# Attention ahead of two expert layers: zero products in two groups, query loads on ScalarE's queue, key transposes in one step

## The chip, the core and the metric

The program runs on one core of one Trainium2 chip. Its engines are TensorE (PE in the profile, its weight loads PEld), VectorE (DVE), ScalarE (ACT), GpSimd (POOL) and SyncE (SP, which only issues DMAs here). The metric is the device time of one execution in microseconds; lower is better.

## The reference

```python
k_p = k.reshape(B, H, Sp, pool, D).mean(axis=3)      # B, H, S, D = 8, 8, 576, 64; pool 8, Sp 72
v_p = v.reshape(B, H, Sp, pool, D).mean(axis=3)
scores = scale * np.matmul(q, k_p.transpose(0, 1, 3, 2))
scores = scores - np.max(scores, axis=-1, keepdims=True)
attn = np.exp(scores)
attn = attn / (np.sum(attn, axis=-1, keepdims=True) + 1e-09)
x = matmul(attn, v_p), as 4608 tokens of 512
x = moe(x)     # noisy gate, the two best of 8 experts: relu(x @ w1[e]) @ w2[e], weighted
x = moe2(x)    # the best of 8 experts, weighted by softmax and by a second sigmoid gate
```

All is in fp32. The change touches the attention part alone.

## The kernel before, in words

The kernel writes every engine's program by hand, with semaphores between them; nothing reorders it. Attention goes through 36 tiles of 128 queries, all 8 heads at once. A pair of batches has nine tiles (`PR`): four of the even batch, one "tail" tile with the last 64 queries of both, four of the odd batch. `first(b)` is the first tile of batch b and `final(b)` the last that reads its K and V.

Every engine runs a loop over i from -4 to 35, and in step i works on several tiles at once. TensorE (`_`, L1037, the loop at L1081) does, in this order: transposes of `prob` of tile i+1 into `psT`; scores of tile i+3 into `psS`; transposes of the queries of tile i+4 into `psQ`; one step for K and V of a coming batch in `psX`; products with V of tile i+1 into `psO`. ScalarE copies `psT` to `pT` (L593), `psQ` to `qT` (L598), does the K/V step's copy, and makes `prob` (Exp, L609) of tile i+3; some steps end with a store of `xa` to DRAM (L622). VectorE does `den`, `rec`, `lgh`, `xa`, `lg2` of tile i (L728 to L750), then `mx` and `diff` of tile i+3 (L756, L759). TensorE may overwrite `psO` with tile i+1 only after VectorE's `xa` and `lgh` of tile i.

`keep_warm` (L1044) issues zero products, whose results nobody reads: one ahead of the transposes of `prob`, two ahead of the scores, one ahead of and one amid the products with V. During the first three steps there are six more.

K and V are pooled by trees of sums. K: the first sum is GpSimd's (L421), the next and the two `kp` sums are VectorE's (`keys`, L706) at the end of step `first(b) - 6`. The transposes of `kp` come in two halves, in steps `first(b) - 5` and `first(b) - 4` (L1119), each followed by ScalarE's copy to `kd` (`keys_out`). V: all sums are GpSimd's (L427 to L437), for b > 1 the one into `vp` after the last tile that reads the same buffer; `values` (step `first(b) - 3`) and `gated` (step `first(b) - 2`) prepare the rest. For batch 0 VectorE makes the V sums in step -3 (L762), after `diff` of tile 0.

SyncE issues all loads in one order (L335 to L359). From batch 2 on that is K, the query tails (even batches), queries, V. K and V wait until the first sum of batch b-2 has read the buffer; queries and tails wait until TensorE has transposed the tiles that use it (`qt_done`). Gates and noise stand between the first loads. After attention a routing part and the two expert layers follow, whose first weights SyncE loads behind the last V.

Of the kernel before, what the change touches and what calls it, by code (L numbers as in the profile page):

```python
# [15 lines left out]
PRIMED = 1  # L16
# [9 lines left out]
E, F = 8, 1024  # L26
# [28 lines left out]
def moe_kernel(nc, q, k, v, w_gate, w_noise, noise, w1a, w2a, w_gate2, w_out2, w1b, w2b, out):  # L55
# [3 lines left out]
    with ExitStack() as ctx:  # L59
# [247 lines left out]
        def _(sp):  # L307
# [20 lines left out]
            def tails_in(pair):  # L328
                if pair:
                    sp.wait_ge(qt_done, PR * (pair - 1) + RQ + 1 + PRIMED)  # L330
                for a in range(2):
                    sp.dma_start(qtail[a * HP:(a + 1) * HP],
                                 q[2 * pair + a, :, RQ * P:S].rearrange("h p d -> p h d")).then_inc(tail_loaded, 16)
# [3 lines left out]
            for m, g, o in ((0, w_gate, 0), (0, w_noise, E), (1, w_gate2, 0), (1, w_out2, E)):  # L337
                sp.dma_start(gates[:, m, :, o:o + E],
                             g.rearrange("(c p) e -> p c e", p=P)).then_inc(gates_loaded, 16)
# [5 lines left out]
            nz_of = nz[:].rearrange("p (g j) e -> p g j e", j=PR)  # L345
            noise_of = noise.rearrange("(g a s) e -> g a s e", a=2, s=S)
            for a in range(2):
                j = a * (RQ + 1)
                for g in range(B // 2):
                    sp.dma_start(nz_of[:, g, j:j + RQ, :], noise_of[g, a, 0:RQ * P, :]  # L350
                                 .rearrange("(p r) e -> p r e", r=RQ)).then_inc(noise_loaded, 16)
                sp.dma_start(nz_of[a * HP:(a + 1) * HP, :, RQ, :], noise_of[:, a, RQ * P:S, :]
                             .rearrange("g p e -> p g e")).then_inc(noise_loaded, 16)
# [200 lines left out]
        def _(act):  # L554
# [6 lines left out]
            act.wait_ge(gates_loaded, 64)  # L561
            act.wait_ge(consts_pool, CONSTS)
            for a in range(2):
                rows = slice(a * HP, (a + 1) * HP)
                act.copy(gbd[rows, :, a * 2 * E:(a + 1) * 2 * E], gates[rows, 0, :, :]).then_inc(gbd_ready, 1)
# [20 lines left out]

            keys_out(0, 0)
            keys_out(0, 1)
            for i in range(-4, NA):
                if tile(i + 1):  # L590
                    act.wait_ge(pt_done, i + 2 + PRIMED)
                    act.wait_ge(pv_done, i + 1 + PRIMED)
                    act.copy(pT[:], psT[0:SP, :, :].rearrange("p a n -> p (a n)")).then_inc(pT_ready, 1)  # L593
                if tile(i + 4):
                    act.wait_ge(qt_done, i + 5 + PRIMED)
                    if i + 4 >= 2:
                        act.wait_ge(s_done, i + 3 + PRIMED)
                    act.copy(qT[:, i % 2].rearrange("p c t -> p (c t)"), psQ[:, 0, :]).then_inc(qT_ready, 1)  # L598
                for b in range(B):
                    if b and i in (first(b) - 5, first(b) - 4):  # L600
                        keys_out(b, i - first(b) + 5)
                    if i == (first(b) - 3):
                        values_out(b)
                    if i == (first(b) - 2):
                        gated_out(b)
                if tile(i + 3):
# [3 lines left out]
                                   scale=SCORE_SCALE).then_inc(prob_ready, 1)  # L610
                if tile(i) and xa_full(i):
# [84 lines left out]
        def _(dve):  # L696
# [20 lines left out]
            keys(0)  # L717
            stored = [16] * XB
            for i in range(-4, NA):
# [42 lines left out]
                if i == -3:  # L762
                    dve.wait_ge(v_loaded[0], 16)
                    halves(vsum[:], vraw[:, 0], 4 * D, v0_sum1)
                    dve.wait_ge(v0_sum1, 1)
                    halves(vsum[:, :, 0:2 * D], vsum, 2 * D, v0_sum2)
                    dve.wait_ge(v0_sum2, 1)
                    halves(vp[:, 0, :, 0:D], vsum, D, v0_ready)
                    halves(vps[:].rearrange("p (h d) -> p h d", d=D), vsum, D, v0_ready)
                for b in range(1, B):  # L770
                    if i == first(b) - 6:
# [265 lines left out]
        def _(pe):  # L1037
# [43 lines left out]
            for i in range(-4, NA):  # L1081
                if tile(i + 1):
                    pe.wait_ge(prob_ready, i + 2 + PRIMED)
                    pe.wait_ge(pT_ready, i + 1 + PRIMED)
                    keep_warm(1, psT[:, 0, :])
# [4 lines left out]
                if tile(i + 3):  # L1090
# [5 lines left out]
                    keep_warm(2, psS[:, 1, :])  # L1096
# [30 lines left out]
                if tile(i + 1):  # L1127
                    pe.wait_ge(xa_ready, i + 1 + PRIMED)
                    pe.wait_ge(lgh_done, i + 1 + PRIMED)
                    keep_warm(1, psO[:, 0, :])  # L1130
# [10 lines left out]
                    t.then_inc(pv_done, 1)  # L1141

# [156 lines left out]
```

## Time and profile before

| | us |
|---|---|
| median of 3 runs | 1996.71 |
| lowest, highest | 1995.63, 1999.14 |
| the profiled execution's own time | 1986.52 |
| its span, first to last instruction | 1984.5 |
| TensorE busy, VectorE, ScalarE, GpSimd | 1863.9, 607.7, 470.7, 897.2 |

The profile is of one execution. The last product of attention starts at 234.95 us of the span; routing follows to about 320 us, then the expert layers, where TensorE is busy nearly all the time. The times of a row are its start and its length in us; the bracket behind a row gives the engine's idle time just before it and what ended it.

### The profile page before, as it was taken

What the parts mean: (1) busy time and instruction counts of PE and PEld (TensorE: products, weight loads), DVE (VectorE), ACT (ScalarE), POOL (GpSimd) and SP (SyncE); (2) the same over time, 40 slices, a digit from 0 to 9 for tenths busy, and PEclk for the clock granted to TensorE, in tenths of its full rate; (3) what the DMA queues carried; (4) which work ended last, traced back from release to release, by engine and by line L of the source; (5) the groups of instructions that cost most, each with busy time, mean ns of one, the idle gap of its engine ahead of it and who ended that gap; (6) DMA issues with size and microseconds to landing.
All of it is one profiled execution on the core that took longest, in us unless ns stands there. A gap on an engine that the chain in (4) does not pass through costs nothing.

```text
span 1984.5 us, 40398 instructions
## 1 busy us (share of the span) xinstructions
PE 1863.9 (94%) x11639; PEld 1503.3 (76%) x11640; DVE 607.7 (31%) x1296; ACT 470.7 (24%) x812; POOL 897.2 (45%) x839
## 2 busy tenths in 40 slices
PE   7998757999999999999999999998699996999997
PEld 4766535888888888888888888865688885888886
DVE  4677694222222222222222222204422221222221
ACT  2544301222222222222222222222022221222221
POOL 3655525536282542725427272160267637616310
PEclk8999978999999999999999999999699998999999
DMA  8866812324252332523325242162033323313100
GB/s 172 223 168 182 290 42 64 85 63 106 41 128 39 86 87 39 129 41 85 85 39 125 40 111 52 22 208 79 17 98 122 105 78 113 117 41 96 44 32 7
DMA packets 100664, 183.49 MB, mean 92 GB/s; under 512 B 19260, under 2 KB 27452, under 8 KB 100608
## 3 DMA queue, kind: packets, MB, share of 16 engines
q1 hardware_dynamic: 67808, 105.09, 18.5%
q0 software_dynamic: 24672, 58.75, 14.3%
q10 hardware_dynamic: 8128, 18.88, 2.8%
q8 instruction: 38, 0.62, 0.1%
q14 instruction: 18, 0.15, 0.0%
HBM read 137.05 MB, written 51.12 MB: 95 GB/s over the span
## 4 chain that ended last, share of the span: by engine, by line
PE 89%; DVE 6%; issue 3%; DMA 1%; ACT 1%; POOL 0%; ACTq 0%; POOLq 0%; DVEq 0%
PE psS L1179 11%; PE psQ L1179 11%; PE psS L1181 11%; PE psQ L1181 11%; PE psS L1180 11%; PE psQ L1180 11%; PE psT L1206 5%; PE psX L1170 3%; PE psO L1139 2%; PE psT L1087 1%; PE psO L1046 1%; PE psS L1101 1%; PE psO L1243 1%; PE psS L1156 1%; DVE oh_hi L793 1%
## 5 line engine op out<-in xcount | busy, mean ns | idle before, releaser
L1179 PE MATMUL psS<-W,xh 128*128 x976 | 393.6, 403 | 22.4 <-POOL W L449 16.6
L1179 PE MATMUL psQ<-W,hh 128*128 x976 | 393.3, 403 | 3.6 <-DVE hl L942 3.6
L1181 PE MATMUL psS<-W,xl 128*128 x976 | 384.0, 393 | 0.0
L1180 PE MATMUL psS<-W,xh 128*128 x976 | 383.4, 393 | 0.0
L1181 PE MATMUL psQ<-W,hl 128*128 x976 | 382.8, 392 | 0.0
L1180 PE MATMUL psQ<-W,hh 128*128 x976 | 380.9, 390 | 0.0
L507 POOL DMA_INDIRECT x<-y,scol x79 | 126.0, 1595 | 511.0 <-issue 259.5
L942 DVE TENSOR_TENSOR hl<-psT,hh 128x512 fp32r<-128x512 f32 x244 | 157.2, 686 | 633.4 <-ACT hh L656 633.4
L449 POOL TENSOR_TENSOR W<-raw,W 128x512 f32 x256 | 329.5, 1297 | 0.0
L642 ACT ACTIVATE y<-psQ,w_all 128x512 f32<-128x512 f32 x122 | 83.9, 688 | 616.6 <-PE psQ L1181 616.6
L1179 PEld LDWEIGHTS psS<-W,xh 128*128 128x128 f32 x976 | 185.3, 190 | 58.8 <-issue 23.9
L1181 PEld LDWEIGHTS psQ<-W,hl 128*128 128x128 f32 x976 | 183.5, 188 | 41.0
L1181 PEld LDWEIGHTS psS<-W,xl 128*128 128x128 f32 x976 | 184.8, 189 | 39.2
L1179 PEld LDWEIGHTS psQ<-W,hh 128*128 128x128 f32 x976 | 183.7, 188 | 38.6 <-issue 4.1
L1180 PEld LDWEIGHTS psS<-W,xh 128*128 128x128 f32 x976 | 185.5, 190 | 35.5
L1180 PEld LDWEIGHTS psQ<-W,hh 128*128 128x128 f32 x976 | 184.3, 189 | 35.6
L637 ACT CAST xh<-psX 128x512 fp32r<-128x512 f32 x122 | 71.6, 587 | 426.5 <-PE psX L1170 426.5
L497 POOL DMA_INDIRECT xg<-x,gcol x122 | 127.0, 1041 | 84.6 <-issue 45.0
L453 POOL CAST W<-raw 128x512 f32 x256 | 153.8, 617 | 14.5 <-issue 7.4
L512 POOL DMA_INDIRECT out_dram<-y,scol x43 | 43.9, 1020 | 247.1 <-ACT y L642 244.2
L927 DVE COPY scol<-idx_all 128x1 int32 (+1 forms) x122 | 18.7, 154 | 404.3 <-DMA x<-y,scol 324.4
L648 ACT ACTIVATE h<-psS 128x512 f32<-128x512 f32 x122 | 73.1, 599 | 258.4 <-PE psS L1181 258.4
(182 smaller groups left out, 1893.7 us busy)
## 6 DMA issues: line engine op xcount, KB each, us to landing
raw<-in_moe_w_dram SPq DMA_DIRECT2D x256, 256.0 KB, 2.7
kraw<-in_k_dram SPq DMA_DIRECT2D x8, 1152.0 KB
vraw<-in_v_dram SPq DMA_DIRECT2D x8, 1152.0 KB
x<-zeros SPq DMA_DIRECT2D x36, 256.0 KB, 3.1
x2t<-x ACTq DMA_DIRECT2D x36, 256.0 KB, 4.1
qb<-in_q_dram SPq DMA_DIRECT2D x8, 1024.0 KB, 10.5
x<-xa ACTq DMA_DIRECT2D x16, 512.0 KB, 4.3
xg<-x,gcol POOLq DMA_INDIRECT x122, 4.1
```

Source lines behind the costliest of these rows:

```text
L449: pool.tensor_tensor(lo, raw[:, j, :], high(j), ALU.subtract).then_inc(chunks_split, 1)
L453: pool.tensor_copy(high(j), raw[:, j, :]).then_inc(split_hi, 1)
L497: pool.indirect_dma_start(xg[:, par, :], None, table, ROWS(ap=gcol[:, par:par + 1], axis=0), bounds_check=bound_x, oob_is_err=False).then_ ...
L507: pool.indirect_dma_start(x2, ROWS(ap=scol[:, par:par + 1], axis=0), y[:, par, :], None, bounds_check=bound_y, oob_is_err=True, compute_op ...
L637: act.copy(xh[:], psX[:, 0, :]).then_inc(xh_ready, 1)
L642: act.activation(y[:, par, :], psQ[:, 0, :], ACT.Copy, scale=w_all[:, bass.ds(t, 1)]).then_inc(y_ready, 1)
L648: act.activation(h[:, 0:512], psS[:, 0, :], ACT.Relu).then_inc(relu_act, 1)
L942: dve.tensor_tensor(hl[:, c * 512:(c + 1) * 512], psT[:, c, :], hh[:, c * 512:(c + 1) * 512], ALU.subtract).then_inc(hl_ready, 1)
L1179: pe.matmul(o, a, hi, start=(c == 0), stop=False)
L1180: pe.matmul(o, a, lo, start=False, stop=False)
L1181: last = pe.matmul(o, b_, hi, start=False, stop=(c == count - 1))
L1206: last = pe.transpose(psT[:, c, f * P:(f + 1) * P], h[:, (4 * c + f) * P:(4 * c + f + 1) * P], ident[:])
```

## The change

1. Zero products per tile: two ahead of the transposes of `prob`, two ahead of the V products, none elsewhere: four in place of five.
2. Queries and tails from batch 2 on are issued by ScalarE, behind its copies to `qT` (queries behind the fourth and the ninth tile of a pair, tails behind the tail tile). ScalarE has waited for the transposes there, so no wait of its own is needed. The gates are its first four issues, and its copies to `gbd` stand in step -3.
3. SyncE issues K and V alone from batch 2 on; V of batch 0 comes third; noise comes behind the last V.
4. Both halves of a batch's keys are transposed in step `first(b) - 4`, the first ahead of the V products, the second behind them.
5. VectorE makes the V sums of batch 0 ahead of its loop. Its keys tree of batch 1 moves from step `first(1) - 6` to `first(1) - 5`.

```diff
@@ SyncE
             def queries_in(b):
-                if b > 1:
-                    sp.wait_ge(qt_done, first(b - 2) + RQ + b % 2 + PRIMED)
                 sp.dma_start(qb[:, b % 2], ...).then_inc(q_loaded[b % 2], 16)
...
             keys_in(0)
             queries_in(0)
-            for m, g, o in (...):
-                sp.dma_start(gates[...], ...)
             values_in(0)
             keys_in(1)
-            tails_in(0)
             values_in(1)
+            tails_in()
             queries_in(1)
-            (the ten noise loads)
             for b in range(2, B):
                 keys_in(b)
-                if b % 2 == 0:
-                    tails_in(b // 2)
-                queries_in(b)
                 values_in(b)
+            for g in range(B // 2 + 1):
+                for a in range(2):
+                    noise_in(a, g)
@@ ScalarE
                     act.copy(qT[:, i % 2].rearrange("p c t -> p (c t)"), psQ[:, 0, :]).then_inc(qT_ready, 1)
+                    pair, j = divmod(i + 4, PR)
+                    if pair < B // 2 - 1:
+                        if j == RQ - 1:
+                            queries_in(2 * pair + 2)
+                        if j == RQ:
+                            tails_in(pair + 1)
+                        if j == PR - 1:
+                            queries_in(2 * pair + 3)
                 for b in range(B):
-                    if b and i in (first(b) - 5, first(b) - 4):
-                        keys_out(b, i - first(b) + 5)
+                    if b and i == first(b) - 4:
+                        keys_out(b, 0)
...
                     act.activation(prob[:, (i + 3) % 2], diff[:, (i + 3) % 2], ACT.Exp,
                                    scale=SCORE_SCALE).then_inc(prob_ready, 1)
+                for b in range(1, B):
+                    if i == first(b) - 4:
+                        keys_out(b, 1)
@@ VectorE
-                    if i == first(b) - 6:
+                    if i == first(b) - (6 if b > 1 else 5):
                         dve.wait_ge(ksum1, b)
                         keys(b)
@@ TensorE
-                    keep_warm(1, psT[:, 0, :])
+                    keep_warm(2, psT[:, 0, :])
...
-                    keep_warm(2, psS[:, 1, :])
...
-                    if b and i in (first(b) - 5, first(b) - 4):
-                        keys(b, i - first(b) + 5)
+                    if b and i == first(b) - 4:
+                        keys(b, 0)
...
-                    keep_warm(1, psO[:, 0, :])
+                    keep_warm(2, psO[:, 0, :])
...
-                        if u == 4:
-                            keep_warm(1, psO[:, 1, :])
...
+                for b in range(1, B):
+                    if i == first(b) - 4:
+                        keys(b, 1)
```

How TensorE's rows stand in one step of the loop, step 0, before. `psO<-zeros_r` and the like are zero products; `psX<-ident,kp` is half a batch's keys.

```order
L1046 MATMUL psT<-zeros_r 128x512
L1087 MATMUL psT<-ident,prob 72x128 x8
L1046 MATMUL psS<-zeros_r 128x512 x2
L1101 MATMUL psS<-kd,qT 64x72 x16
L1116 MATMUL psQ<-ident,qtail 128x128 x4
L1055 MATMUL psX<-ident,kp 128x72 x4
L1046 MATMUL psO<-zeros_r 128x512
L1139 MATMUL psO<-vp,pT 64x81 x8
L1046 MATMUL psO<-zeros_r 128x512
L1139 MATMUL psO<-vp,pT 64x81 x8
```

TensorE's rows in the same step 0 with the change:

```order
L1066 MATMUL psT<-zeros_r 128x512 x2
L1107 MATMUL psT<-ident,prob 72x128 x8
L1120 MATMUL psS<-kd,qT 64x72 x16
L1135 MATMUL psQ<-ident,qtail 128x128 x4
L1075 MATMUL psX<-ident,kp 128x72 x4
L1066 MATMUL psO<-zeros_r 128x512 x2
L1156 MATMUL psO<-vp,pT 64x81 x16
L1075 MATMUL psX<-ident,kp 128x72 x4
```

The pair ahead of the scores and the one amid the V products are gone, the other two places have two each, and the second half of the keys stands behind the V products.

VectorE's rows from behind the keys tree of batch 0 to that of batch 1, before (`ksum` and `kp` are the keys tree, `vsum`, `vp`, `vps` the V sums of batch 0):

```order
L756 TENSOR_REDUCE mx<-psS 128x8
L759 TENSOR_TENSOR diff<-psS,mx 128x576
L704 TENSOR_TENSOR vsum<-vraw 72x2048
L704 TENSOR_TENSOR vsum<-vsum 72x8x128
L704 TENSOR_TENSOR vp<-vsum 72x8x64
L704 TENSOR_TENSOR vps<-vsum 72x512
L756 TENSOR_REDUCE mx<-psS 128x8
L759 TENSOR_TENSOR diff<-psS,mx 128x576
L704 TENSOR_TENSOR ksum<-ksum 72x8x128
L704 TENSOR_TENSOR kp<-ksum 72x8x64 x2
```

VectorE's rows over the same stretch with the change:

```order
L725 TENSOR_TENSOR vsum<-vraw 72x2048
L725 TENSOR_TENSOR vsum<-vsum 72x8x128
L725 TENSOR_TENSOR vp<-vsum 72x8x64
L725 TENSOR_TENSOR vps<-vsum 72x512
L784 TENSOR_REDUCE mx<-psS 128x8
L787 TENSOR_TENSOR diff<-psS,mx 128x576
L784 TENSOR_REDUCE mx<-psS 128x8
L787 TENSOR_TENSOR diff<-psS,mx 128x576
L784 TENSOR_REDUCE mx<-psS 128x8
L787 TENSOR_TENSOR diff<-psS,mx 128x576
L725 TENSOR_TENSOR ksum<-ksum 72x8x128
L725 TENSOR_TENSOR kp<-ksum 72x8x64 x2
```

The V sums moved ahead of the first `mx`, and the keys tree of batch 1 behind the third `diff`.

## Rows read from the trace of the kernel before

**Rows 1.** Stretches: from:to, length, busy us by engine, granted clock, DMA share, GB/s.
```profile
38.00:100.00 62.00, 61.00 (x1024) 45.58 (x1014) 40.72 (x90) 32.06 (x54) 42.10 (x15) 1.00 0.83 211
116.00:118.00 2.00, 2.00 (x18) 1.30 (x18) 1.64 (x3) 0.44 (x2) 1.92 (x2) 0.51 0.85 262
136.00:142.00 6.00, 5.74 (x100) 4.35 (x101) 5.69 (x10) 2.46 (x6) 5.09 (x3) 1.00 0.02 5
```

**Rows 2.** TensorE in time: start, length, line, out<-in, count [idle before, releaser].
```profile
57.84 0.39 PE L1046 MATMUL psT<-zeros_r 128*128 128x512 bf16 x1
58.06 1.04 PE L1087 MATMUL psT<-ident,prob 128*72 128x128 f32 x8
58.94 0.59 PE L1046 MATMUL psS<-zeros_r 128*128 128x512 bf16 x2
59.46 0.73 PE L1101 MATMUL psS<-kd,qT 64*64 64x72 f32 x32
...
60.61 0.38 PE L1046 MATMUL psO<-zeros_r 128*128 128x512 bf16 x1
60.92 0.79 PE L1139 MATMUL psO<-vp,pT 72*64 72x81 f32 x16
61.65 0.39 PE L1046 MATMUL psO<-zeros_r 128*128 128x512 bf16 x1
...
62.69 0.39 PE L1046 MATMUL psT<-zeros_r 128*128 128x512 bf16 x1
```

**Rows 3.** TensorE in time, around the keys tree of batch 4.
```profile
107.05 0.79 PE L1139 MATMUL psO<-vp,pT 72*64 72x81 f32 x16
...
114.85 0.44 PE L1055 MATMUL psX<-ident,kp 72*128 72x72 f32 x4 [3.10 <-DVE kp L704]
...
116.53 1.35 PE L1139 MATMUL psO<-vp,pT 72*64 72x81 f32 x16
...
124.49 0.79 PE L1139 MATMUL psO<-vp,pT 72*64 72x81 f32 x16
```

**Rows 4.** VectorE in time: the two `kp` sums of batches 2, 4 and 5.
```profile
62.97 1.29 DVE L704 TENSOR_TENSOR kp<-ksum 72x512 f32<-72x512 f32 x2
...
109.10 5.61 DVE L704 TENSOR_TENSOR kp<-ksum 72x512 f32<-72x512 f32 x2
...
136.49 2.36 DVE L704 TENSOR_TENSOR kp<-ksum 72x512 f32<-72x512 f32 x2
```

**Rows 5.** GpSimd in time, beside the second and third of these.
```profile
109.15 5.01 POOL L427 TENSOR_TENSOR vsum<-vraw 72x2048 f32<-72x2048 f32 x1 [10.81 <-DMA vraw<-in_v_dram]
...
136.91 1.39 POOL L434 TENSOR_TENSOR vp<-vsum 72x512 f32<-72x512 f32 x1 [1.87 <-PE psO L1139]
```

**Rows 6.** Waits of SyncE's queue, 0 to 240 us: waiter, releaser, total, times, longest.
```profile
SPq L332 <- PE psQ L1116: 53.1, 3, 30.7
```

**Rows 7.** Waits of the engines, the same stretch.
```profile
PE psX L1055 <- DVE kp L704: 9.2, 3, 5.1
```

**Rows 8.** VectorE and ScalarE in time, in the quiet tile of rows 2.
```profile
58.60 0.68 DVE L745 TENSOR_TENSOR xa<-psO,rec 128x512 f32<-128x512 f32 x1
...
59.13 1.01 ACT L593 COPY pT<-psT 72x1024 f32<-72x1024 f32 x1 [2.33 <-PE psT L1087]
```

**Rows 9.** VectorE and TensorE in time, before the first tile.
```profile
23.42 2.28 DVE L704 TENSOR_TENSOR vsum<-vraw 72x2048 f32<-72x2048 f32 x1
...
28.42 0.71 PE L1065 MATMUL psX<-ident,vps 72*128 72x72 f32 x4 [5.95 <-DVE vps L704]
...
39.46 0.79 PE L1139 MATMUL psO<-vp,pT 72*64 72x81 f32 x16
```

**Rows 10.** GpSimd in time: V of batch 1.
```profile
39.37 4.54 POOL L427 TENSOR_TENSOR vsum<-vraw 72x2048 f32<-72x2048 f32 x1 [4.64 <-DMA vraw<-in_v_dram]
```

**Rows 11.** SyncE's DMA issues in time: start, time to issue.
```profile
24.31 4.87 SPq L325 DMA_DIRECT2D qb<-in_q_dram  x1
...
91.39 2.14 SPq L332 DMA_DIRECT2D qtail<-in_q_dram  x2
```

More of the change, by code:

```diff
@@ L332, in tails_in, with noise_in @@
                     sp.dma_start(qtail[a * HP:(a + 1) * HP],
[L333 removed]
+                                 q[a, :, RQ * P:S].rearrange("h p d -> p h d")).then_inc(tail_loaded, 16)
+            def noise_in(a, g):
+                nz_of = nz[:].rearrange("p (g j) e -> p g j e", j=PR)
+                noise_of = noise.rearrange("(g a s) e -> g a s e", a=2, s=S)
+                if g < B // 2:
+                    j = a * (RQ + 1)
+                    sp.dma_start(nz_of[:, g, j:j + RQ, :], noise_of[g, a, 0:RQ * P, :]
+                                 .rearrange("(p r) e -> p r e", r=RQ)).then_inc(noise_loaded, 16)
+                else:
+                    sp.dma_start(nz_of[a * HP:(a + 1) * HP, :, RQ, :], noise_of[:, a, RQ * P:S, :]
+                                 .rearrange("g p e -> p g e")).then_inc(noise_loaded, 16)
@@ L346, in _ @@
[L346 to L353, printed above, removed]
@@ L559, in _ @@
                 act.sem_inc(s, 16)
-            act.wait_ge(gates_loaded, 64)
+            for m, g, o in ((0, w_gate, 0), (0, w_noise, E), (1, w_gate2, 0), (1, w_out2, E)):
+                act.dma_start(gates[:, m, :, o:o + E],
+                              g.rearrange("(c p) e -> p c e", p=P)).then_inc(gates_loaded, 16)
             act.wait_ge(consts_pool, CONSTS)
-            for a in range(2):
-                rows = slice(a * HP, (a + 1) * HP)
-                act.copy(gbd[rows, :, a * 2 * E:(a + 1) * 2 * E], gates[rows, 0, :, :]).then_inc(gbd_ready, 1)
             def keys_out(b, part):
@@ L585, in gated_out, with queries_in, tails_in @@
                          .rearrange("p (h e) -> p h e", e=2 * E)).then_inc(vw_ready, 1)
+            def queries_in(b):
+                act.dma_start(qb[:, b % 2], q[b, :, 0:RQ * P].rearrange("h (p r) d -> p h (r d)", r=RQ)
+                              ).then_inc(q_loaded[b % 2], 16)
+            def tails_in(pair):
+                for a in range(2):
+                    act.dma_start(qtail[a * HP:(a + 1) * HP],
+                                  q[2 * pair + a, :, RQ * P:S].rearrange("h p d -> p h d")).then_inc(tail_loaded, 16)
             keys_out(0, 0)
@@ L589, in _ @@
             for i in range(-4, NA):
+                if i == -3:
+                    act.wait_ge(gates_loaded, 64)
+                    act.wait_ge(consts_pool, CONSTS)
+                    for a in range(2):
+                        rows = slice(a * HP, (a + 1) * HP)
+                        act.copy(gbd[rows, :, a * 2 * E:(a + 1) * 2 * E], gates[rows, 0, :, :]).then_inc(gbd_ready, 1)
                 if tile(i + 1):
@@ L717, in _ @@
             keys(0)
+            dve.wait_ge(v_loaded[0], 16)
+            halves(vsum[:], vraw[:, 0], 4 * D, v0_sum1)
+            dve.wait_ge(v0_sum1, 1)
+            halves(vsum[:, :, 0:2 * D], vsum, 2 * D, v0_sum2)
+            dve.wait_ge(v0_sum2, 1)
+            halves(vp[:, 0, :, 0:D], vsum, D, v0_ready)
+            halves(vps[:].rearrange("p (h d) -> p h d", d=D), vsum, D, v0_ready)
             stored = [16] * XB
```

16 lines of the change are left out of this document (1 added, 15 removed).

## The prediction

> **What bounds the kernel now.** Read the stretches first [rows 1]: only the attention part, the first 237 us of the span, holds code that the change touches. From 38 to 100 us TensorE is busy 61.0 of 62 us at full clock, so there it sets the pace, with VectorE at 40.7 and ScalarE at 32.1 us. Then read TensorE's own rows for one quiet tile [rows 2]; starts count there, since recorded ends overlap. From 57.84 to 62.69 us is one tile, 4.85 us, with five zero products: one ahead of the transposes of `prob`, two ahead of the scores, one ahead of and one amid the products with V. Third, read where the pace breaks. Two tiles between 107.05 and 124.49 us take 17.44 us [rows 3] where 2 x 4.85 + 0.5 (two groups of small K transposes) = 10.2 were due: 7.2 us lost. TensorE waits 3.10 us for `kp`, then runs 1.35 us records in place of 0.79. At 116 to 118 us the granted clock is 0.51 [rows 1], the 1.2 GHz level, after 4.2 us nearly without work; that slow tile alone (116.53 to 124.49) lost 7.96 - 5.1 = 2.9 us.
>
> The cause of the wait stands on VectorE and GpSimd. The two `kp` sums take 1.29 us alone, 5.61 us at 109.10 and 2.36 us at 136.49 [rows 4]. Beside the long one GpSimd begins `vsum` at 109.15 for 5.01 us, beside the other `vp` at 136.91 [rows 5]: a sum of SBUF operands on one of these engines stands still while one runs on the other. The rows show the lock; the page "SBUF — State Buffer" of the Trainium skill, "SBUF: two separate sides", calls it an exclusive lock taken for the whole instruction by whoever starts first. By that rule, the trace agrees.
>
> The V of batch 4 came then because SyncE holds it behind the query tails, which wait for TensorE: 53.1 us in three waits [rows 6]. TensorE's waits for `kp` are 9.2 us in three, the longest 5.1 [rows 7]; the 5.1 us is batch 6, the same pattern 2.0 us longer, so 9.2 us lost. Batches 5 and 7 have only the `vp` collision, 2.36 - 1.29 = 1.07 us, of which some 0.4 us each gets through. Old losses: 7.2 + 9.2 + 0.8 = 17.2 us.
>
> **Zero products.** A product alone ahead of fp32 work costs 0.22 (57.84 to 58.06) or 0.31 us (60.61 to 60.92); the one amid the V products costs 62.69 - 61.65 - 0.73 = 0.31; the pair costs 0.52, so a second one in a group costs 0.21 [rows 2]. Removed: 0.52 + 0.31; added: 2 x 0.21; net 0.41 us per tile. Over the 33 periods that hold scores this is 13.5 us, and 0.1 for each of the last two: 13.7 us. The low end is one product and nothing for switching operand types, 33 x 0.21 = 6.9. No other engine takes over: new time from the end of the V products to the next ones' start is 0.43 + 0.88 + 1.15 = 2.5 us, and `xa` is done 1.44 us after that end; `pT` is done 1.2 us after the transposes, TensorE needs it after 1.15 + 0.52 = 1.7 us [rows 2, 8]. The thinnest cover is 0.5 us; ScalarE being 0.5 us late in each tile would take it all.
>
> **The start.** VectorE now sums V of batch 0 ahead of the loop. It began at 23.42 us; with the gates off SyncE's queue, V should land some 2 us earlier (below nothing: not at all; above: 4). After it, TensorE's V transposes at 28.42 lead to the first V products at 39.46, 11.0 us [rows 9]. Less there: two zero products in slow clock, 1.0, two in fast, 0.5, one group of K transposes, 0.25; more: 0.4. So 9.7 us, and the first V products start at 28.42 - 2.1 + 9.7 = 36.0: a gain of 3.5 us (1.3 to 5.5). ScalarE's table load now stands behind its first wait for the K transposes; 1.3 us of it lie inside TensorE's wait for V (bounds 0 and 1.3). The four gate issues are hidden there too.
>
> **Keys and POOL, batch by batch.** SyncE now waits only for the K or V buffer that GpSimd frees, and issues nothing behind query waits, so from batch 3 on K and V land a batch early. GpSimd is then always through with `vsum` and stands at `vp`, which waits for the V products of an earlier tile. VectorE's keys tree still stands in the same tile, and the next `den` to `xa` is queued behind it; TensorE waits for `xa`. From the start of the scores the tree ends after 4.8 us and `xa` after 6.1; TensorE in the new order asks for `xa` after 5.6 us, or 6.1 where the tile holds the gate product. Odd batches 3, 5, 7: 1.07 us of collision [rows 4] makes a wait of 1.1 us each, 3.3. Even batches 2, 4, 6: the V products end 0.5 us earlier, before the first `kp`, so GpSimd can slip in its `vp` and `vps` ahead of both `kp`: up to twice 1.3 us [rows 5], I take 2.5 over 1.07 since the start of `vp` falls inside `ksum`; wait 3.0 us each (bounds 0.5 and 3.3), 9.0. At 3.0 us without work I keep the full clock; the lowest seen followed 4.2.
>
> Batch 1 is the bad one. Its tree moves one tile later, to 36.6 us (2.3 behind the scores' start at 34.3, which is 1.7 ahead of the V products at 36.0). Its V was picked up at 39.37 us [rows 10]; without the tails (0.26 MB at 211 GB/s, 1.2 us) and the gates ahead of it, it lands near 36.5. GpSimd's `vsum` (4.5), its second step (2.4) and `vp` (1.3) then share the time with the tree: 6.5 us of delay (0 if V lands after 39, 7.6 at most), a TensorE wait of 6.7 and a slow-clock tile at 2.9: 9.6 us, against nothing before.
>
> **Queries on ScalarE.** On SyncE two tails took 2.14 us to issue when little was queued, a query load 4.87 when much was [rows 11]. ScalarE is busy 32.1 / 62 x 4.85 = 2.5 us of a tile, so a query issue of a tail's length, 1.1 us, fits. The tails stand ahead of the first half of `kd`, which TensorE wants before the second half of the keys: 1.2 us each (bounds 0.5 and 3), hidden in batch 1's wait and open in batches 3 and 5: 2.4 us. The second half's copy (0.8 us) fits under the next tile's transposes. Noise leaves the front of the queue; it is read only after attention and costs nothing there.
>
> **Sum.** 13.7 + 17.2 + 3.5 - 9.6 - 9.0 - 3.3 - 2.4 = 10.1 us. The profiled execution took 1986.5 us (span 1984.5), so it would take 1976.4. The median shown is 1996.7, 10.2 above the profiled one; the same gain gives **1986.6 us**.
>
> **A page against the change.** SyncE's queue is idle at 136 to 142 us (DMA share 0.02, 5 GB/s) while loads are still to come [rows 1]: waits order the loads, bandwidth does not. The Trainium skill, "DMA: Bandwidth & Descriptors", "Issuing engines are not separate DMA queues", says that loads from several engines run on the same 16 DMA engines, so spreading them saves only issue time. What that mechanism would make of this kernel is rival 3.
>
> **Rivals.**
> 1. V of batch 1 lands after 39 us, or GpSimd slips past the tree: 9.6 us are not lost, 1977.0. For it: it needs 2.5 us only. 25 in 100.
> 2. The clock falls after each even batch's wait and once more: 4 x 2.9 = 11.6 us, 1998.2. For it: four zero products in place of five and waits of 3 us; against: at 136 to 142 us the clock stays 1.00 with waits. 12 in 100.
> 3. Bandwidth sets when V lands: batches 4 and 6 keep 7.2 + 9.2 in place of 6.0, 1997.0. Against: the idle queue above. 5 in 100.
> 4. ScalarE or VectorE sets the tile, the zero products were free: 13.7 us less gain, 2000.3. Against: the covers above. 5 in 100.
> 5. Slower: ScalarE stands in its own DMA issues as SyncE did, 4.9 us for each of six query loads and 9 for each of three tail pairs [rows 11]. With 1.7 us free in a tile that is 6 x 3.2 + 3 x 6.1 = 37.5 us: 2024. It decides from 10.1 / 9 + 1.7 = 2.8 us per issue. For it: the rows at the start; against: its queue holds only stores. 8 in 100.
>
> **How the numbers follow.** The forecast has 45 in 100, its own range 1981 to 1992. The range 1974 to 1999 takes in rivals 1 to 3 and the bounds of the even batches, leaves out 5, most of 4, and a tail below. A measurement of this kernel tells 0.2%, 4 us, from no change. Faster by more: the forecast but for a few (42), rival 1 (25), the better part of 2 and 3 (3): 0.70. Within 0.2%: 0.17. Slower: rival 5 and what is left of 4: 0.13.
>
> **What would show it.** Quiet tiles of 4.4 us; first V products near 36; TensorE's waits for `xa`, not for `kp`, one after each tree, longest in batch 1, 3 us after even and 1 us after odd ones; `kp` pairs of 2.4 to 4 us beside `vp` and `vps`; no `vsum` beside a tree from batch 3 on; ScalarE issues of about 1 us. It would be wrong with quiet tiles of 4.8 us, or granted clock below 1.00 after batch 2.

## The result, and the profile after

The changed kernel takes 1984.84 us, the median of 17 runs (1975.7 to 1995.2), against 1997.65 us for the kernel before in its 17 runs beside it: 12.8 us less, ratio 0.9934 [0.9917, 0.9951]. Its profiled execution, the fastest of the 17, took 1975.7 us with a span of 1973.7, where before had 1986.5 and 1984.5: 10.8 us less. 1986.6 us was forecast, a gain of 10.1. Two executions that fell in a slow state, one of z_only at 1993.9 us and one of the kernel before beside tails_late, are in no ratio below.

The quiet tile, answering to [rows 2], TensorE in time:

```profile
210.43 1.36 PE L1156 MATMUL psO<-vp,pT 72*64 72x81 f32 x32
211.72 0.61 PE L1066 MATMUL psT<-zeros_r 128*128 128x512 bf16 x2
212.16 1.04 PE L1107 MATMUL psT<-ident,prob 128*72 128x128 f32 x8
213.13 0.73 PE L1120 MATMUL psS<-kd,qT 64*64 64x72 f32 x32
213.79 0.66 PE L1135 MATMUL psQ<-ident,qb 128*128 128x128 f32 x4
214.50 0.38 PE L1066 MATMUL psO<-zeros_r 128*128 128x512 bf16 x1
214.81 1.35 PE L1156 MATMUL psO<-vp,pT 72*64 72x81 f32 x32
```

From V products to V products it is 214.81 - 210.43 = 4.38 us, 0.47 less than 4.85. The V products come in one record and take 211.72 - 210.43 = 1.29 us from start to next start, where the two halves of [rows 2] took some 0.72 each beside the product between them. Of the two zero products ahead of the V products the trace holds one; the 0.71 us from 213.79 to 214.50, for query transposes that take 0.49 before, has room for the other.

TensorE in time where the pace breaks, answering to [rows 3] and [rows 9]: the first V products, then batches 1, 2, 3, 6 and 7.

```profile
35.03 0.36 PE L1156 MATMUL psO<-vp,pT 72*64 72x81 f32 x4
...
44.64 0.71 PE L1075 MATMUL psX<-ident,kp 72*128 72x72 f32 x4 [4.93 <-DVE kp L725]
46.19 0.63 PE L1066 MATMUL psO<-zeros_r 128*128 128x512 bf16 x1 [0.83 <-DVE xa L773]
46.75 2.43 PE L1156 MATMUL psO<-vp,pT 72*64 72x81 f32 x32
...
54.73 1.35 PE L1156 MATMUL psO<-vp,pT 72*64 72x81 f32 x32
...
71.39 0.63 PE L1066 MATMUL psO<-zeros_r 128*128 128x512 bf16 x1 [2.82 <-DVE xa L773]
71.96 2.43 PE L1156 MATMUL psO<-vp,pT 72*64 72x81 f32 x32
79.01 1.35 PE L1156 MATMUL psO<-vp,pT 72*64 72x81 f32 x32
...
102.57 0.29 PE L1075 MATMUL psX<-ident,kp 72*128 72x72 f32 x2 [1.52 <-issue]
...
168.56 0.38 PE L1066 MATMUL psO<-zeros_r 128*128 128x512 bf16 x1 [2.65 <-DVE xa L773]
168.87 2.00 PE L1156 MATMUL psO<-vp,pT 72*64 72x81 f32 x32
175.11 1.35 PE L1156 MATMUL psO<-vp,pT 72*64 72x81 f32 x32
...
191.34 0.38 PE L1066 MATMUL psO<-zeros_r 128*128 128x512 bf16 x1 [2.44 <-DVE xa L773]
```

The first V products begin at 35.03 us (39.46 before); from them to 54.73 are two tiles, 19.7 us, of which some 9.5 were due: batch 1 costs 10.2. The causes stand on VectorE and GpSimd, answering to [rows 4, 5, 10]: VectorE in time, the `kp` sums of batches 1, 2, 4, 6 and 7, then GpSimd in time, batches 1 and 2.

```profile
36.86 7.63 DVE L725 TENSOR_TENSOR kp<-ksum 72x512 f32<-72x512 f32 x2
...
66.39 3.31 DVE L725 TENSOR_TENSOR kp<-ksum 72x512 f32<-72x512 f32 x2
...
118.38 2.37 DVE L725 TENSOR_TENSOR kp<-ksum 72x512 f32<-72x512 f32 x2
...
163.72 3.31 DVE L725 TENSOR_TENSOR kp<-ksum 72x512 f32<-72x512 f32 x2
186.23 3.59 DVE L725 TENSOR_TENSOR kp<-ksum 72x512 f32<-72x512 f32 x2
```

```profile
35.62 5.58 POOL L422 TENSOR_TENSOR vsum<-vraw 72x2048 f32<-72x2048 f32 x1 [3.11 <-DMA vraw<-in_v_dram]
41.28 2.67 POOL L424 TENSOR_TENSOR vsum<-vsum 72x1024 f32<-72x1024 f32 x1
...
66.07 1.41 POOL L429 TENSOR_TENSOR vp<-vsum 72x512 f32<-72x512 f32 x1 [1.78 <-PE psO L1156]
67.44 1.71 POOL L432 TENSOR_TENSOR vps<-vsum 72x512 f32<-72x512 f32 x1
```

In batch 1 the two `kp` sums share the time with GpSimd's three V sums, 7.63 us instead of 1.29. Batch 2's stand beside `vp` and `vps`; batches 3, 4 and 5, with 2.36 or 2.37 us, let one of the two pass.

The waits from 0 to 240 us, answering to [rows 6, 7]: those of the engines, then of SyncE's queue (waiter, releaser, total, times, longest).

```profile
PE psO L1066 <- DVE xa L773: 12.5, 7, 2.8
...
PE psX L1075 <- DVE kp L725: 4.9, 1, 4.9
```

```profile
SPq L313 <- POOL ksum L416: 58.3, 4, 23.4
SPq L320 <- POOL vsum L422: 18.7, 5, 5.9
```

SyncE now waits for the buffers that GpSimd frees and no longer for TensorE, as the diff says. TensorE waits for `xa` after every tree and for `kp` only in batch 1. The granted clock, answering to [rows 1] (stretch, length, busy us of PE, PEld, DVE, ACT and POOL, clock, DMA share, GB/s):

```profile
43.10:53.30 10.20, 7.83 (x83) 5.96 (x84) 5.80 (x13) 3.10 (x6) 7.76 (x4) 0.50 0.80 199
70.40:77.20 6.80, 5.81 (x51) 4.13 (x56) 3.77 (x9) 0.79 (x2) 6.80 (x2) 0.50 0.95 277
169.40:172.80 3.40, 3.40 (x32) 2.55 (x29) 2.14 (x6) 0.68 (x1) 3.40 (x2) 0.50 0.64 185
```

```profile
191.00:195.00 4.00, 3.66 (x75) 2.89 (x76) 3.30 (x9) 1.23 (x2) 4.00 (x6) 1.00 0.52 133
```

It is 0.50, the 1.2 GHz level, in batches 1, 2 and 6, and 1.00 after the wait of 2.44 us in batch 7. On ScalarE's queue, answering to [rows 11], a query load takes 0.39 us to issue and the two tails 1.35:

```profile
92.85 0.39 ACTq L583 DMA_DIRECT2D qb<-in_q_dram  x1
...
98.39 1.35 ACTq L588 DMA_DIRECT2D qtail<-in_q_dram  x2
```

The last tile's V products begin at 226.43 us (233.91 before): 7.5 of the 10.8 us of span are won by then. The other 3.3 lie behind attention, in code that the diff does not touch. Over the fourteen traces of this document the time from the last V products to the end of the span lies between 1747.3 and 1752.4 us; before has 1750.6, and the changed kernel's 1747.3 is the shortest of all. The 3.3 us are inside that spread, and nothing ties them to the change.

### The profile page after: what moved, and what is told of

The parts are those of the page before. It is cut to its first block, busy times and chain, and to the rows that moved or that the text cites. A ratio compares the mean times of both kernels' runs of the same rounds, so it can differ in the third digit from the quotient of the medians.

```text
span 1973.7 us, 40273 instructions
## 1 busy us (share of the span) xinstructions
PE 1840.6 (93%) x11549; PEld 1496.2 (76%) x11604; DVE 612.5 (31%) x1296; ACT 471.6 (24%) x812; POOL 900.5 (46%) x839
## 4 chain that ended last, share of the span: by engine, by line
PE 88%; DVE 7%; issue 3%; DMA 1%; ACT 1%; POOL 0%; POOLq 0%; ACTq 0%; DVEq 0%; SPq 0%
PE psS L1199 11%; PE psS L1201 11%; PE psS L1200 11%; PE psQ L1199 11%; PE psQ L1201 11%; PE psQ L1200 11%; PE psT L1226 5%; PE psX L1190 3%; PE psO L1156 2%; PE psT L1107 1%; PE psO L1263 1%; PE psS L1176 1%; PE psS L1120 1%; DMA vraw<-in_v_dram 1%; DVE oh_hi L813 1%
## 5 line engine op out<-in xcount | busy, mean ns | idle before, releaser
L947 DVE COPY scol<-idx_all 128x1 int32 (+1 forms) x122 | 18.8, 154 | 396.5 <-DMA x<-y,scol 316.7
```

## The experiments

All but start_undone were timed in five rounds beside the kernel before. The ratio is to the runs of that kernel in the same rounds, whose median was 1996.82 us for z_only to vp_after_tree, 1997.34 for b1_apart to tails_late, 1990.78 for best and best_z2 and 1991.35 for all_apart; so medians of different groups are not to be divided by each other. Line numbers shift by a few in each.

| kernel | median us | ratio to before [95%] | last V products at | two `kp` sums, batches 1 to 7 |
|---|---|---|---|---|
| before | 1997.65 | 1 | 233.91 | 1.29 1.29 1.29 5.61 2.36 7.64 2.36 |
| changed | 1984.84 | 0.9934 [0.9917, 0.9951] | 226.43 | 7.63 3.31 2.36 2.37 2.36 3.31 3.59 |
| z_only | 1979.49 | 0.9913 [0.9882, 0.9944] | 222.32 | 1.29 1.29 1.29 1.29 1.29 3.31 3.60 |
| z_undone | 1990.56 | 0.9982 [0.9961, 1.0002] | 237.41 | 7.63 3.43 2.36 3.43 2.36 3.43 2.36 |
| loads_only | 1988.52 | 0.9972 [0.9954, 0.9989] | 235.26 | 4.38 3.43 2.36 3.43 2.36 3.43 2.37 |
| vp_after_tree | 1972.57 | 0.9899 [0.9870, 0.9928] | 216.84 | 4.38, then six of 1.29 |
| b1_apart | 1984.17 | 0.9938 [0.9919, 0.9957] | 231.60 | 1.29 4.38 2.36 2.36 2.37 3.31 3.60 |
| both_apart | 1971.00 | 0.9877 [0.9849, 0.9904] | 217.45 | seven of 1.29 |
| halves_back | 1983.43 | 0.9930 [0.9908, 0.9953] | 229.47 | 1.29 7.63 2.36 3.31 2.36 3.32 3.59 |
| tails_late | 1986.04 | 0.9964 [0.9942, 0.9986] | 229.71 | 4.38 3.31 2.37 1.29 2.36 3.31 3.59 |
| start_undone | 1985.02, one run | none | 232.99 | 4.38 3.32 2.36 3.32 2.37 3.31 3.60 |
| best | 1965.25 | 0.9866 [0.9841, 0.9891] | 210.42 | 1.29 1.29 7.64, then four of 1.29 |
| best_z2 | 1958.43 | 0.9837 [0.9810, 0.9864] | 206.43 | 1.29 1.29 3.31, then four of 1.29 |
| all_apart | 1955.91 | 0.9820 [0.9783, 0.9856] | 201.75 | seven of 1.29 |

The last two columns are from one profiled execution each, which lies anywhere in its kernel's spread (19 us for before and for the changed kernel, 25 for z_only): they tell where the time goes, the ratio tells how much. The last column has the `kp` pair alone. Where it reads 4.38, and in batch 6 of z_only, batch 2 of both_apart and batch 3 of best_z2, the sum ahead of the pair, `ksum`, met GpSimd too and took 2.9 to 5.4 us in place of 1.21.

**z_only**: the kernel before with the new zero products and nothing else.

```diff
-                    keep_warm(1, psT[:, 0, :])
+                    keep_warm(2, psT[:, 0, :])
...
-                    keep_warm(2, psS[:, 1, :])
...
-                    keep_warm(1, psO[:, 0, :])
+                    keep_warm(2, psO[:, 0, :])
...
-                        if u == 4:
-                            keep_warm(1, psO[:, 1, :])
```

> The kernel before with the new zero products alone (two ahead of the transposes of prob, two ahead of the V products). Theory: each tile loses 0.41 us of TensorE time that nothing covers, so quiet tiles take 4.44 us, and the time falls by the 13.7 us of the prediction, to a ratio of 0.993; V of batches 4 and 6 still lands in the trees. Rival, the zero products were cover for another engine: quiet tiles stay near 4.85 us and the time at 1.000. A second rival, the loads set the pace of attention as a whole: quiet tiles shorten, but the waits for V grow by as much, ratio 0.998 or above.

Its quiet tile is 62.20 - 57.83 = 4.37 us, and its ratio is as good as that of the whole change. TensorE in time:

```profile
57.83 1.35 PE L1136 MATMUL psO<-vp,pT 72*64 72x81 f32 x32
...
62.20 1.36 PE L1136 MATMUL psO<-vp,pT 72*64 72x81 f32 x32
```

Batches 4 and 5 met no GpSimd sum in this trace, batches 6 and 7 did; TensorE waited 2.42 and 2.74 us for GpSimd's `vps` in batches 1 and 5 instead. So shorter tiles meet the V sums, which start when their load has landed, at other places. Its runs lie between 1962.6 and 1987.6 us; that the meetings change from run to run is a guess from these times, which no second trace shows.

**z_undone**: the changed kernel with the five zero products of before, the same edit backwards.

> The changed kernel with the zero products put back as before, five per tile. Theory: quiet tiles take 4.85 us again; of the 13.7 us some 2.5 are not lost, since TensorE asks for xa 0.4 us later behind each tree; about 11 us above the changed kernel, ratio 0.999 to the kernel before. Rival, the loads alone made the gain: the ratio stays at 0.993.

No gain over before is left that the interval can tell from nothing. Against the changed kernel's ratio it is 0.0048 more, 9.6 us: by these ratios the zero products are about three quarters of the gain. By z_only they are all of it and more, as their ratio alone is 0.9913. The parts do not add up, since each also moves the meetings of the other engines.

This trace holds three even batches, 2, 4 and 6, with the same wait for `xa`. TensorE in time:

```profile
72.28 1.22 PE L1159 MATMUL psO<-vp,pT 72*64 72x81 f32 x16 [2.38 <-DVE xa L773]
125.02 0.79 PE L1159 MATMUL psO<-vp,pT 72*64 72x81 f32 x16 [2.39 <-DVE xa L773]
174.66 1.21 PE L1159 MATMUL psO<-vp,pT 72*64 72x81 f32 x16 [2.38 <-DVE xa L773]
```

From 72.2 to 79.2 and from 174.6 to 181.6 us the granted clock is 0.52, from 125.0 to 128.0 it is 1.00. The length of the wait did not decide.

**loads_only**: before, with only the placing of loads, as in the change (and the copies to `gbd` in step -3, which go with it).

```diff
-            tails_in(0)
+            tails_in()
...
-                if b % 2 == 0:
-                    tails_in(b // 2)
-                queries_in(b)
...
+                        if j == RQ - 1:
+                            queries_in(2 * pair + 2)
+                        if j == RQ:
+                            tails_in(pair + 1)
+                        if j == PR - 1:
+                            queries_in(2 * pair + 3)
```

> The kernel before with the new placing of loads alone (K and V on SyncE, queries, tails and gates on ScalarE, noise last, gbd copied in step -3); trees, key transposes and zero products as before. Theory: no vsum beside the trees of batches 4 and 6, so 16.4 us less, but vp and vps beside every tree (kp pairs of 2.4 to 3.6 us, waits of up to 2 us) and vsum of batch 1 beside its tree (5 to 8 us): 3 to 9 us faster than before, ratio 0.996 to 0.998. Rival, bandwidth sets when V lands: the waits at batches 4 and 6 stay near 3 and 5 us and the ratio is 1.000 or above.

The `vsum` of batches 4 and 6 is gone from beside the trees, but each tree from batch 2 on now stands beside `vp` or `vps`, 3.43 us in even batches and 2.36 in odd ones. What it trades leaves 0.3% of gain. Batch 1 meets the V sums even with the tree in its old place, before the first V products (TensorE in time):

```profile
46.40 0.71 PE L1073 MATMUL psX<-ident,kp 72*128 72x72 f32 x4 [6.08 <-DVE kp L722]
```

GpSimd had picked up V of batch 1 at 36.23 us (39.37 before), and the tree began at 36.53 (35.25 before). So the new order of loads is enough for the collision in batch 1, and the later tree is not needed for it.

**vp_after_tree**: the changed kernel, but GpSimd starts `vp` only when the next keys tree is through.

```diff
                 if b > 1:
                     pool.wait_ge(pv_done, final(b - 2) + 1 + PRIMED)
+                    pool.wait_ge(kp_done, 2 * b + 2)
```

> The changed kernel with one more wait on GpSimd: from batch 2 on it makes vp only after both kp sums of VectorE's keys tree. Theory, the port lock between vp, vps and the kp sums makes TensorE's waits behind the trees: kp pairs of 1.29 us for batches 2 to 7, TensorE waits of 0.5 us or less there, no slow clock from batch 2 on, some 12 us faster than the changed kernel, ratio 0.987 to the kernel before. Rival, VectorE's own load in that tile is what is late: the waits stay at 1 us and more, 3 us of gain at most. A loss is possible if V of the next batch is then ready too late: TensorE would wait for vps.

All six later trees run clean, and the ratio is 0.0035 below the changed kernel's, with intervals that overlap only from 0.9917 to 0.9928. GpSimd in time, batch 2:

```profile
69.38 1.27 POOL L430 TENSOR_TENSOR vp<-vsum 72x512 f32<-72x512 f32 x1 [3.04 <-DVE kp L726]
```

GpSimd is idle for 3.04 us ahead of `vp` instead of 1.78 and then takes 1.27 us instead of 1.41, and no wait of TensorE for `vps` follows. TensorE's waits for `xa` after these trees, 1.22 to 2.82 us in the changed kernel, are now 0.62 at most. The gain is less than the 12 us that were expected, and the clock did not stay up: it fell to 0.50 once more, at 98 to 101.5 us, around an idle time of 1.79 us at 98.42 that the profile puts down to no other engine ("issue").

**b1_apart**: the same for batch 1 alone, ahead of its `vsum`.

```diff
                 if b == 1:
                     pool.wait_ge(v0_ready, 2)
+                    pool.wait_ge(kp_done, 4)
```

> The changed kernel with one wait more: GpSimd begins the V sums of batch 1 only after VectorE's keys tree of batch 1. Theory, the lock on vsum makes the loss at batch 1: its kp pair takes 1.29 us in place of 7.63, TensorE's waits of 4.93 and 0.83 us there go, and with them the slow clock from 43 to 53 us; the V sums then end near 48 us, so TensorE waits up to 2 us for vps. 6 to 9 us faster than the changed kernel, ratio about 0.990. Rival, the tree's place in VectorE's program is what is late: the wait for kp goes but the one for xa grows, 2 us of gain at most.

Batch 1's tree is clean, and nothing is won. V's sums are now late for TensorE, and the collision has moved to batch 2, where `ksum` and the `kp` pair take 3.28 and 4.38 us. TensorE in time:

```profile
48.30 0.45 PE L1086 MATMUL psX<-ident,vps 72*128 72x72 f32 x4 [3.42 <-POOL vps L433]
...
69.92 0.63 PE L1067 MATMUL psO<-zeros_r 128*128 128x512 bf16 x1 [5.96 <-DVE xa L774]
```

In batch 3 it has the waits of the changed kernel to the hundredth, 0.39 us for `kd` and 1.52 of "issue"; but here the granted clock is 0.50 from 101.2 to 107.4 us.

**both_apart**: both waits.

> The changed kernel with both waits, V sums of batch 1 behind its tree and vp behind the tree from batch 2 on. Theory: the two costs add up, some 12 and 6 to 9 us: all kp pairs of 1.29 us, last V products near 210 us, 19 us faster than the changed kernel, ratio 0.984. Rival, the clock or the loads take part of it back: 14 us or less.

Every `kp` pair takes 1.29 us, but the two gains did not add up to the 0.984 that was expected. It is not faster than vp_after_tree by more than the intervals allow (0.9877 and 0.9899). In batch 1 TensorE waits 1.46 us for `kd`, whose copy stood behind two tails that took ScalarE 2.81 us to issue, and 2.17 us for GpSimd's `vps`, with the clock at 0.50 from 49.5 us on. And the VectorE row ahead of the `kp` pair of batch 2 shows a collision one step earlier, 2.90 us instead of 1.21, and TensorE waits 2.32 us for `xa` there.

```profile
63.70 2.90 DVE L727 TENSOR_TENSOR ksum<-ksum 72x1024 f32<-72x1024 f32 x1
66.63 1.29 DVE L727 TENSOR_TENSOR kp<-ksum 72x512 f32<-72x512 f32 x2
```

**halves_back**: the changed kernel with the keys transposed in two steps again, and the tree of batch 1 in its old place.

```diff
-                    if i == first(b) - (6 if b > 1 else 5):
+                    if i == first(b) - 6:
...
-                    if b and i == first(b) - 4:
-                        keys(b, 0)
+                    if b and i in (first(b) - 5, first(b) - 4):
+                        keys(b, i - first(b) + 5)
```

> The changed kernel with the key transposes in two steps as before, and so batch 1's tree one tile earlier again. Theory: that tree then runs at about 32.5 to 35 us, right ahead of the V sums that GpSimd picks up at 35.6, so the loss of batch 1 (10 us with its slow clock) is gone unless V lands 1 us earlier; behind the other trees TensorE asks for kp one tile earlier, which costs 0.3 us each at most, since it waits for xa there anyway. 5 to 9 us faster than the changed kernel, ratio 0.989 to 0.991. Rival, having both halves in one step is worth something of its own: ratio 0.993 or above.

The ratio is the changed kernel's. That is the number of the rival, but not for its reason: batch 1 is clean, its tree ending at 35.84 us just ahead of the V sums at 35.96, and batch 2 has the 7.63 us, with a TensorE wait of 5.59 us for `kp`.

**tails_late**: the tails are issued at the end of ScalarE's step, behind both copies of `kd`.

```diff
-                        if j == RQ:
-                            tails_in(pair + 1)
...
                         keys_out(b, 1)
+                if tile(i + 4) and tail(i + 4) and (i + 4) // PR < B // 2 - 1:
+                    tails_in((i + 4) // PR + 1)
```

> The changed kernel with ScalarE issuing the query tails at the end of the same step, behind both kd copies and prob. Theory: the two issues (1.4 us) no longer stand ahead of the first kd half; TensorE's waits for kd behind the V products at batches 3 and 5 go, 0.6 us each, 1 to 2 us in all, below what the timing can tell but seen in the tile periods (4.9 us in place of 5.5 at batch 5). Rival, the issues hurt wherever they stand: pT of the next tile comes 0.5 us or more later and the period stays at 5.5 us.

Batch 5 shows the tails' price in a quiet place. TensorE in time, tails_late and then the changed kernel:

```profile
149.62 1.35 PE L1156 MATMUL psO<-vp,pT 72*64 72x81 f32 x32
154.54 1.35 PE L1156 MATMUL psO<-vp,pT 72*64 72x81 f32 x32
```

```profile
147.17 1.35 PE L1156 MATMUL psO<-vp,pT 72*64 72x81 f32 x32
149.02 0.47 PE L1075 MATMUL psX<-ident,kp 72*128 72x72 f32 x4 [0.50 <-ACT kd L568]
152.66 1.35 PE L1156 MATMUL psO<-vp,pT 72*64 72x81 f32 x32
```

The tile takes 4.92 us instead of 5.49, so the tails cost 0.57 us there. In batch 3 the wait for `kd` is gone too, but the idle time that the profile calls "issue" is 2.25 us in place of 1.52, the clock falls, and the tile takes 8.88 us in place of 7.06. The total did not fall.

**start_undone**: the V sums of batch 0 back behind the first softmax steps.

```diff
+                if i == -3:
+                    dve.wait_ge(v_loaded[0], 16)
+                    halves(vsum[:], vraw[:, 0], 4 * D, v0_sum1)
...
```

> The changed kernel with VectorE's V sums of batch 0 back in step -3, behind diff of tile 0. Theory: V is landed at 20.7 us in the changed kernel and diff of tile 0 would be done near 24, so the sums start some 3 us later and the first V products with them, at 37 to 38 us in place of 35.0. Rival, the gain at the start came from the products and the queue alone: 35.0 stays.

The first V products begin at 38.69 us instead of 35.03: 3.7 us, one trace against one. The five traces whose start is the same (the changed kernel, vp_after_tree, b1_apart, both_apart, tails_late) put them between 35.03 and 37.09, so the early V sums bring 1.6 to 3.7 us. From the total of a single run nothing is read.

**best**: halves_back, `vp` of batches 2 to 7 behind the tree, and the `vsum` of batches 1 and 2 behind theirs.

```diff
+                if b < 3:
+                    pool.wait_ge(kp_done, 2 * b + 2)
                 pool.tensor_tensor(vsum[:], vraw[:, b % 2, :, 0:4 * D], vraw[:, b % 2, :, 4 * D:8 * D], ALU.add).then_inc(vsum1, 1)
```

> The changed kernel with the key transposes in two steps as before (batch 1's tree one tile earlier), and with GpSimd kept off every tree: the V sums of batches 1 and 2 start only after the tree of the same batch, vp of batches 3 to 7 too. Theory: the tree of batch 1 ends before its V lands, so that the V sums are not late there; the collision that the runs before only moved from batch 1 to batch 2 has no place left. All kp pairs 1.29 us, TensorE waits behind trees of 1 us or less, the last V products near 205 us, a ratio of 0.980 to 0.985. Rival, what one wait gives the next takes (vps of batch 2 late, as vps of batch 1 was): ratio 0.988, as with both waits alone.

It is faster than the changed kernel, though short of the 0.985 that was expected, and the collision has moved on once more, to the first batch whose `vsum` is free. VectorE and then GpSimd in time, batch 3:

```profile
76.74 7.64 DVE L725 TENSOR_TENSOR kp<-ksum 72x512 f32<-72x512 f32 x2
```

```profile
75.83 5.25 POOL L424 TENSOR_TENSOR vsum<-vraw 72x2048 f32<-72x2048 f32 x1 [2.15 <-DMA vraw<-in_v_dram]
```

**best_z2**: best with one zero product per group, two per tile.

```diff
-                    keep_warm(2, psT[:, 0, :])
+                    keep_warm(1, psT[:, 0, :])
...
-                    keep_warm(2, psO[:, 0, :])
+                    keep_warm(1, psO[:, 0, :])
```

> The same kernel with one zero product in each of the two groups, two per tile. Theory by TensorE's rows: another 0.42 us per tile less, quiet tiles of 3.95 us, 14 us faster than with four, unless ScalarE's or VectorE's own round is longer than that (they are busy 2.5 to 3.2 us of a tile, but the copy to pT and the two waits behind it leave 0.5 us less cover): quiet tiles between 3.95 and 4.2 us. Rival, the zero products hold the clock: it falls behind waits of 1 us or in quiet tiles, and the kernel is slower than with four.

Quiet tiles of 3.94 us (4.38 with four products), at full clock. The granted clock was 0.50 in three stretches of 6.8 us, each of which began during or just behind a wait of TensorE: two "issue" waits, of 2.91 and 1.90 us, and the wait of 4.61 us for `kp` in batch 3. Four-product kernels show such a fall after "issue" waits of 1.52 us (b1_apart), so the missing zero products are not shown to be its cause. The ratio is 0.9837 against 0.9866 with overlapping intervals: faster by the medians, not shown by the intervals.

**all_apart**: best_z2 with the wait ahead of `vsum` in every batch, without the `if b < 3`.

> The kernel with two zero products per tile and the key transposes in two steps, and now with GpSimd's V sums of every batch behind the tree of the same batch, so that they cannot meet whenever V lands. Theory: the 7.64 and 3.31 us kp pair of batch 3 goes (TensorE's waits of 4.6 to 4.9 and 0.8 to 1.0 us and the slow clock behind them, 8 us), and no new collision can take its place; all kp pairs 1.29 us, last V products near 199 us, ratio 0.979 to 0.981. Rival, the V sums are then late for values, three steps later (they take 9.5 us of some 13): TensorE waits for vps in each batch and the ratio is 0.984 or more.

All seven trees run clean, and 1955.91 us is the lowest median of all, 0.9820 of before, though best_z2's interval overlaps it. One row stands out in it. ScalarE, then TensorE in time:

```profile
92.45 6.81 ACTq L642 DMA_DIRECT2D x<-xa  x1
99.36 1.01 ACT L605 COPY pT<-psT 72x1024 f32<-72x1024 f32 x1 [6.23 <-issue]
```

```profile
100.42 2.43 PE L1155 MATMUL psO<-vp,pT 72*64 72x81 f32 x32 [4.11 <-ACT pT L605]
```

A store that ScalarE otherwise issues in 0.33 us took 6.81, and the copies that TensorE needs were queued behind it. The granted clock was 0.50 for the 6.8 us that followed. The same store, the sixth of the loop, took 4.2 to 4.7 us in vp_after_tree, both_apart, halves_back and tails_late and 2.3 in b1_apart, but 0.34 in the changed kernel; it held TensorE up less there (0.73 us for `pT` in halves_back). This is rival 5's mechanism, on stores and, in both_apart, on the tails; no query load shows it.

## Why the prediction was right, and where it was not

The direction and the main mechanisms stand: shorter tiles, an earlier start, new collisions in place of the old ones. That the size came so close (12.8 us by the times, 10.8 by the spans, 10.1 forecast) is partly luck. Up to the last V products, where the sum was made, 7.5 us were won and not 10.1; another 3.3 came from behind attention, which the sum does not touch, and inside the 7.5 several errors cancelled. One step failed by the prediction's own signs, the granted clock.

- **Zero products**, 13.7 us: mis-sized. The quiet tile fell by 0.48 us (4.85 to 4.37), times 33 periods 15.8. The product amid the V products, read as 0.31, brought 1.77 - 1.29 = 0.48, since the V products themselves run closer together in one group. The pair ahead of the scores, read as 0.52, brought 0.43: from transposes to scores it is 213.13 - 212.16 = 0.97 where it was 1.40. The last two tiles won 0.25 each (0.1 forecast). z_only and z_undone confirm the tile: 4.37 and 4.85.
- **Start**, 3.5 us: right in size. First V products at 35.03 rather than 36.0, a gain of 4.4, inside the range of 1.3 to 5.5. start_undone and z_only put 1.6 to 3.7 us on the moved V sums and 1.5 on the zero products (37.97 in place of 39.46); the forecast had 2.1 and 1.5.
- **Old losses**, 17.2 us: gone as forecast. They were read 0.5 too high: the 9.2 of batch 6 came from the wait alone, and its V products start at 161.06 and two tiles later at 179.87, 18.8 us where 10.2 were due, so 8.6; with 7.2 and twice 0.42 that is 16.7. The 9.2 us of `kp` waits in [rows 7] hold one of 1.01 at 15.57, before the first tile. SyncE holds V behind no query wait, and no `vsum` stands beside a tree from batch 3 on. They are not a fixed debt of the old loads, though: z_only, which keeps them, had a clean tree in batch 4 and 3.31 us in place of 7.64 in batch 6.
- **Batch 1**, 9.6 us: right in size. V was picked up at 35.62 us (36.5 forecast), in the same moment as the tree began (36.6 forecast); 10.2 us lost: TensorE's waits were 4.93 us for `kp` and 0.83 for `xa` (6.7 forecast), the slow tile took 7.98 us where some 4.9 were due, 3.1 more (2.9 forecast), and the rest is 0.6 of "issue" and slow rows ahead of that tile. b1_apart shows the cause by removing it. It also shows that the loss could not be had back alone.
- **Even and odd batches**, 9.0 and 3.3 us: right in sum, wrong in the rule. The waits for `xa` after the trees of batches 2 to 7 were 2.82, 1.22, 1.32, 1.22, 2.65 and 2.44 us, 11.7 in all for 12.3. Batch 4 had the odd kind and batch 7 the even kind. Which of `vp` and `vps` slips in ahead of the `kp` sums hangs on more than the parity; z_undone and loads_only, with slower tiles, did show the parity (3.43 and 2.36 us by turns).
- **"At 3.0 us without work I keep the full clock"**: wrong, the clearest miss. The clock stood at 0.50 after the waits of 2.82 and 2.65 us. The tile after batch 2's was 7.05 us where the next took 4.93, the tile after batch 6's 6.24: 2.1 and 1.3 us. Rival 2 was this mechanism; it came in two of three even batches, and at 1.3 to 2.1 us rather than 2.9. The prediction had itself named a granted clock below 1.00 after batch 2 as a sign that it would be wrong. What failed is the reason given, that the lowest wait with a fall behind it had been 4.2 us: one row of before was no bound. Nor is any length in the other traces one. z_undone has waits of 2.38, 2.39 and 2.38 us, with a fall at the first and third; b1_apart has one at a wait of 1.52 us that the changed kernel passed at 1.00.
- **Tails on ScalarE**, 2.4 us for batches 3 and 5: mis-sized in batch 5, 0.57 us in place of 1.2. In batch 3 the tile took 7.06 us, 2.1 more than 4.93, but of that only 0.39 us is a wait for `kd`. Another 1.52 is idle time in which TensorE waited for nothing that the profile shows ("issue"). A smaller one, 0.96 us, follows at 110.40; before has one of 1.00 at 54.79. These were in no term.
- **Rivals 1, 3, 4 and 5**: 1 did not come, as V of batch 1 was there at 35.62 us. Quiet tiles of 4.37 rule out 4. Of 3: bandwidth did not hold V to its old time, since no `vsum` stands beside a tree from batch 3 on. Of 5: query loads took ScalarE 0.37 to 0.39 us to issue here and two tails 1.35 to 1.47, not 4.9 and 9; the long issues of other kernels were those of stores and, in both_apart, of tails.

Put together for the profiled execution up to the last V products: 16.7 + 15.8 + 0.5 (the last two tiles) + 4.4 - 10.2 leaves 27.2, and 7.5 were won, so batches 2 to 7 lost 19.7 where 14.7 were forecast. 11.7 of it are the waits, 3.4 the clock, 2.7 the two tiles with tails, 1.0 the later issue wait; 0.9 is not placed.

Over all the runs, the GpSimd sums and VectorE's keys tree met in some batch as long as nothing ordered them. b1_apart, halves_back and best each cleared a batch or two and met the collision in the next. The Trainium skill, "SBUF — State Buffer", section "SBUF: two separate sides", has the lock go to whoever starts first. The trace agrees in [rows 4, 5]: the first `kp` sum began at 109.10 us, `vsum` at 109.15 and took 5.01 us in place of the 4.53 of a free one, about the rest of that `kp` sum more, and the pair ended at 114.71, just behind `vsum` at 114.16. Where a semaphore keeps GpSimd back until the tree is through, the `kp` pair took 1.29 us in every batch.

Still open: what an "issue" wait of 0.7 to 2.9 us is; why the sixth store took 2.3 to 6.8 us to issue in six kernels and 0.34 in the changed one; what decides whether the clock falls at a wait of 1.5 to 2.7 us; and whether transposing both halves of the keys in one step is worth anything, since halves_back moved the tree of batch 1 as well.

## What to carry to other kernels

Sums of SBUF operands on VectorE and on GpSimd exclude each other, so let a semaphore decide who goes first. After clearing one collision, look at the next batch before counting the gain. Where TensorE is full, each zero product costs its own time and the break in the work around it: here two fewer per tile (four to two) brought the tile from 4.38 to 3.94 us with the clock at full in the quiet tiles.

## What the runs showed of the hardware that was not expected

- The granted clock was at 0.50 after TensorE waits of 2.82 and 2.65 us in the changed kernel, and 1.00 after one of 2.44 us. No bound lies between them: a wait of 2.38 us brought a fall twice in z_undone and one of 2.39 none, a wait of 1.52 us one in b1_apart and none in the changed kernel. The kernel before had shown a fall only after some 4 us without much work.
- A VectorE pair of sums of 1.29 us took one of a few lengths beside GpSimd in all the kernels above: 2.36, 3.31, 3.43, 3.60, 4.38, 5.61 or 7.64 us, each within 0.01. With 4.38 the sum ahead of the pair was stretched as well.
- The issue of one store on ScalarE's queue took 6.81 us in place of 0.33 in all_apart, and that of the same store 2.3 to 4.7 us in five other kernels.
